# Block 0 in two halves of 256 tokens, with its loads reordered, in a causal mix followed by two feed-forward layers

### What does this kernel compute?

```python
w = softmax(weight_gen, axis=-1)                       # 7 taps for each token and head
x_pad = concatenate([zeros((B, 6, D)), x], axis=1)     # causal halo of 6 rows
out = einsum('bshk,bskhg->bshg', w, x_unf)             # x_unf: the 7 last rows of each token
h = out @ w_in1;  x2 = (h * sigmoid(h)) @ w_out1       # FFN1, SiLU
h = x2 @ w_in2
g = (a0 + a1*h + a2*h**2 + a3*h**3) / (1 + |b0|*|h| + |b1|*h**2 + 1e-6)
return g @ w_out2                                      # FFN2, rational gate
```

### What was edited?

Block 0 is taken in two halves of 256 tokens (two of its four rows per partition): mix, transposes, splits, FFN1 and gate run over all 8 steps for half 0 and then again for half 1, with `in_proj` on 256 columns and `out_proj` on two of four token groups. `w_in1` arrives in two lots, columns of steps 0 and 1 first, and each lot is split into its high parts when it has landed. The halo rows are loaded next to `x` without a wait for a memset; the zero rows at the two batch starts are set on DVE; the taps of blocks 1 and of 2 to 15 are loaded after the weights of FFN1. Block 1's load of `x` waits for the second half of block 0's mix. From block 1 on the program is as before, with counts shifted by one. Cut to its core:

```diff
+        WIN_LOADS = [[(0, 2), (2, STEPS)], [(0, STEPS)]]
-        WIN_CUTS = [[(0, 1), (1, 4), (4, STEPS)], [(0, STEPS)]]
+        WIN_CUTS = [[(0, 2), (2, 5), (5, STEPS)], [(0, STEPS)]]
+        HALF = NT // 2
...
         @block.sync
             load_taps(0)
             sp.dma_start(xc[:, HALO * D:], x_rows[:, 0:J * D]).then_inc(s_x, 16)
-            load_taps(1)
-            sp.wait_ge(s_zero, 1)
             for e in range(BATCH):
                 lo, hi = e * BPART + 1, (e + 1) * BPART
                 sp.dma_start(xc[lo:hi, 0:HALO * D], x_rows[lo - 1:hi - 1, (TPP - HALO) * D:]).then_inc(s_x, 16)
-            sp.dma_start(raw[0][:, 0:F], w_in1[0:P, :]).then_inc(s_win[0], 16)
-            for q in range(2):
-                sp.dma_start(raw[0][q * DB:(q + 1) * DB, F:2 * F], w_in1[P:D, :]).then_inc(s_win[0], 16)
+            for load in range(len(WIN_LOADS[0])):
+                load_win(0, w_in1, load)
             sp.dma_start(wout[0][:, :, :], w_out1.rearrange("(f p) d -> p f d", p=P)).then_inc(s_wout[0], 16)
+            load_taps(1)
             load_taps(2)
...
-            sp.wait_ge(s_attn, 2)
+            sp.wait_ge(s_attn, 4)
             sp.dma_start(xc[:, back * D:], x_rows[:, 0:(ROWS - back) * D]).then_inc(s_x, 16)
...
         @block.tensor
+            def transpose_half(h):
+                if h == 0:
+                    pe.wait_ge(s_ident, 2)
+                else:
+                    pe.wait_ge(s_x1_hi, 3)
+                    pe.wait_ge(s_x1_lo, 3)
+                pe.wait_ge(s_attn, 2 * h + 2)
+                transpose_in(attn, x1_psum(0), s_t1, [h])
+            def in1_half(h, i):
+                n = h * STEPS + i
+                if h == 0:
+                    pe.wait_ge(s_win_lo, win_lo_count(i))
+                when(pe, s_silu, n - 1)
+                in_proj(0, hidden1(0, i), i, s_in1, (s_x1_hi, s_x1_lo, h) if i == 0 else None, half(h))
+            def out1_half(h, i):
+                pe.wait_ge(s_silu, h * STEPS + i + 1)
+                out_proj(0, y1, g1[:, i % 2, :], i, s_out1, js=[2 * h, 2 * h + 1])
...
-            pe.wait_ge(s_ident, 2)
-            transpose_x1(0)
-            pe.wait_ge(s_win_hi, 2)
-            in1(0, 0)
-            pe.wait_ge(s_wout[0], 16)
+            def first_half():
+                transpose_half(0)
+                in1_half(0, 0)
+                for i in range(STEPS):
+                    if i == 1:
+                        pe.wait_ge(s_wout[0], 16)
+                    if i > 0:
+                        out1_half(0, i - 1)
+                    if i == STEPS - 1:
+                        transpose_half(1)
+                    if i < STEPS - 1:
+                        in1_half(0, i + 1)
+                out1_half(0, STEPS - 1)
+                in1_half(1, 0)
+            first_half()
             body(0)
...
         @block.scalar
+            def silu_half(h, i):
+                m = h * STEPS + i
+                act.wait_ge(s_in1, m + 1)
+                when(act, s_out1, m - 1)
+                gate = g1[:, i % 2, :].rearrange("p (q n) -> p q n", q=2)
+                nc.scalar.activation(gate[:, :, half(h)], hidden1(0, i)[:, :, half(h)], ACT.Silu).then_inc(s_silu, 1)
...
-            taps_exp(0)
-            act.wait_ge(s_const, 1)
-            split_win_hi(0)
-            split_hi(x1_psum(0), xa_hi[0], xb_hl[0], 0, s_t1, s_x1_hi)
-            taps_exp(1)
+            def first_half():
+                taps_exp(0)
+                act.wait_ge(s_const, 1)
+                split_win_hi(0, 0)
+                split_hi_half(0)
+                split_win_hi(0, 1)
+                silu_half(0, 0)
+                for i in range(1, STEPS):
+                    silu_half(0, i)
+                    if i == 2:
+                        taps_exp(1)
+                    if i == STEPS - 2:
+                        split_hi_half(1)
+            first_half()
             iterations(act, body)
...
         @block.vector
+            for e in range(BATCH):
+                dve.memset(xc[e * BPART:e * BPART + 1, 0:HALO * D], 0.0).then_inc(s_zero, 1)
             taps_dve(0, False)
             taps_dve(0, True)
             for lot in range(len(MIX_LOTS) - 1):
-                mix(0, lot)
+                mix(0, lot, [0, 1])
             split_win_lo(0, 0)
-            taps_dve(1, False)
-            split_lo(x1_psum(0), xa_hi[0], xa_lo[0], xb_hl[0], 0, s_x1_hi, s_x1_lo)
+            split_lo_half(0)
             split_win_lo(0, 1)
             split_win_lo(0, 2)
+            for lot in range(len(MIX_LOTS) - 1):
+                mix(0, lot, [2, 3])
+            taps_dve(1, False)
             taps_dve(1, True)
+            split_lo_half(1)
             iterations(dve, body)
```

More of the change, by code:

```diff
@@ L114, in causal_mix_then_two_ffn_kernel @@
         s_taps = [sem(f"s_taps{n}") for n in (0, 1, 2)]
-        s_win = [sem(f"s_win{n}") for n in (1, 2)]
+        s_win = [[sem("s_win1_first"), sem("s_win1_rest")], [sem("s_win2")]]
         s_wout = [sem(f"s_wout{n}") for n in (1, 2)]
@@ L237, in causal_mix_then_two_ffn_kernel, with half @@
         HK = H * K
-        WIN_CUTS = [[(0, 1), (1, 4), (4, STEPS)], [(0, STEPS)]]
+        WIN_LOADS = [[(0, 2), (2, STEPS)], [(0, STEPS)]]
+        WIN_CUTS = [[(0, 2), (2, 5), (5, STEPS)], [(0, STEPS)]]
+        HALF = NT // 2
+        def half(h):
+            return slice(h * HALF, (h + 1) * HALF)
         def win_lo_count(i):
@@ L247, in load_x @@
             def load_x(b):
-                when(sp, s_attn, b * 2)
+                sp.wait_ge(s_attn, b * 2 + 2)
                 sp.dma_start(xc[:, :], x_rows[:, bass.ds((b * J - HALO) * D, ROWS * D)]).then_inc(s_x, 16)
@@ L258, in load_taps, with load_win @@
                 sp.dma_start(tf[:, lo * HK:hi * HK], wg_rows[:, lo * HK:hi * HK]).then_inc(s_taps[lot], 16)
+            def load_win(n, w, load):
+                first, last = WIN_LOADS[n][load]
+                cols = slice(first * 2 * P, last * 2 * P)
+                a, b = raw[n][:, 0:F], raw[n][:, F:2 * F]
+                sp.dma_start(a[:, cols], w[0:P, cols]).then_inc(s_win[n][load], 16)
+                for q in range(2):
+                    sp.dma_start(b[q * DB:(q + 1) * DB, cols], w[P:D, cols]).then_inc(s_win[n][load], 16)
             tf = late_g[:, edge[0]:edge[1]]
@@ L282, in _ @@
                 sp.dma_start(xc[lo:hi, 0:back * D], x_rows[lo - 1:hi - 1, (TPP - back) * D:]).then_inc(s_x, 16)
-            sp.dma_start(raw[1][:, 0:F], w_in2[0:P, :]).then_inc(s_win[1], 16)
-            for q in range(2):
-                sp.dma_start(raw[1][q * DB:(q + 1) * DB, F:2 * F], w_in2[P:D, :]).then_inc(s_win[1], 16)
+            load_win(1, w_in2, 0)
             sp.dma_start(wout[1][:, :, :], w_out2.rearrange("(f p) d -> p f d", p=P)).then_inc(s_wout[1], 16)
@@ L296, in _ @@
         def _(pool):
-            pool.memset(xc[:, 0:HALO * D], 0.0).then_inc(s_zero, 1)
             pool.memset(q0col[:, :], Q0).then_inc(s_const, 1)
@@ L311, in _, with transpose_in, in_proj @@
         def _(pe):
-            def transpose_in(src, dst, done):
-                for j in range(J):
+            def transpose_in(src, dst, done, pairs=range(J // 2)):
+                for j in [2 * c + q for c in pairs for q in range(2)]:
                     at = (j % 2) * 2 * P
                     nc.tensor.transpose(dst[:, 0, j * P:(j + 1) * P], src[:, j // 2, at:at + P], ident[:, :])
-                for c in range(J // 2):
+                for c in pairs:
                     last = nc.tensor.transpose(dst[:, 1, c * P:(c + 1) * P], src[:, c, P:P + 2 * DB], ident[:, :])
                 last.then_inc(done, 1)
-            def in_proj(n, h, i, done, split=None):
+            def in_proj(n, h, i, done, split=None, cols=slice(0, NT)):
                 pairs = [(win_a_hi[n], xa_hi[n]), (win_a_lo[n], xa_hi[n]), (win_a_hi[n], xa_lo[n]),
@@ L338, in in_proj, with out_proj @@
                         f = 2 * i + q
-                        last = nc.tensor.matmul(h[:, q, :], w[:, f * P:(f + 1) * P], v[:, :],
+                        last = nc.tensor.matmul(h[:, q, cols], w[:, f * P:(f + 1) * P], v[:, cols],
                                                 start=(c == 0), stop=(c == len(pairs) - 1))
                 last.then_inc(done, 1)
-            def out_proj(n, y, g, i, done, halves=None):
+            def out_proj(n, y, g, i, done, halves=None, js=range(J)):
                 for q in range(2):
@@ L348, in out_proj @@
                     f = 2 * i + q
-                    for j in range(J):
+                    for j in js:
                         last = nc.tensor.matmul(
@@ L354, in out_proj @@
                 last.then_inc(done, 1)
+            def transpose_half(h):
[15 more added lines that the diff above has]
+                out_proj(0, y1, g1[:, i % 2, :], i, s_out1, js=[2 * h, 2 * h + 1])
             def transpose_x1(b):
-                when(pe, s_silu, b * STEPS - (1 if only1(b - 1) else 0))
-                pe.wait_ge(s_attn, b * 2 + 2)
```

(111 more changed lines are left out.)

### What did one profiled run look like?

How to read it: one execution, slowest core, us unless ns; L and a number is a source line. 1 busy time by engine, 2 the same in 40 slices (tenths; PEclk the granted TensorE clock), 3 DMA queues, 4 the chain that set the end, 5 groups by cost and what they waited for, 6 DMA issues and landing times.

```text
span 1327.3 us, 18041 instructions
## 1 busy us (share of the span) xinstructions
PE 1284.5 (97%) x6848; PEld 1170.4 (88%) x6848; DVE 1193.9 (90%) x1149; ACT 1009.5 (76%) x1012; POOL 1.7 (0%) x8
## 2 busy tenths in 40 slices
PE   2999999999999999999999999999999999999888
PEld 2888999999999999999999999999999999999777
DVE  6979898989989899898999989899898999987997
ACT  3467877877877877877877877877877877878975
POOL 0000000000000000000000000000000000000000
PEclk9999999999999999999999999999999999999989
DMA  9400000000000000000000000000000000000000
GB/s 255 106 6 4 28 12 30 12 30 0 12 30 12 30 0 12 30 12 30 12 30 0 12 30 12 30 0 13 28 12 30 12 30 0 12 0 13 1 0 24
DMA packets 10373, 31.46 MB, mean 24 GB/s; under 512 B 1013, under 2 KB 5491, under 8 KB 9713
## 3 DMA queue, kind: packets, MB, share of 16 engines
q1 hardware_dynamic: 10352, 31.19, 7.6%
HBM read 24.89 MB, written 6.29 MB: 23 GB/s over the span
## 4 chain that ended last, share of the span: by engine, by line
PE 92%; ACT 3%; DVE 2%; issue 1%; DMA 1%; SPq 0%; DVEq 0%; ACTq 0%
PE y L350 48%; PE h L339 42%; DMA num<-in_moe_w_in_dram 1%; DVE den L654 1%; PE y L317 1%; PE h L317 0%; ACT inv L515 0%; ACT L482 0%; DVE num L637 0%; ACT num L500 0%; PE y L339 0%; ACT g L482 0%; DVE den L661 0%; DVE num L645 0%; PE y L319 0%
## 5 line engine op out<-in xcount | busy, mean ns | idle before, releaser
L350 PE MATMUL y<-wout,g 128*128 128x192 f32 x2048 | 353.6, 326 | 1.5 <-ACT g L482 1.5
L350 PEld LDWEIGHTS y<-wout,g 128*128 128x128 f32 x2048 | 338.0, 190 | 10.7 <-ACT g L482 1.9
L350 PE MATMUL y<-wout,num 128*128 128x192 f32 x1920 | 331.7, 326 | 1.7 <-DVE num L673 1.5
L350 PEld LDWEIGHTS y<-wout,num 128*128 128x128 f32 x1920 | 315.2, 190 | 2.4 <-DVE num L673 1.8
L482 ACT ACTIVATE g<-h 128x1024 f32<-128x1024 f32 x128 | 131.4, 1027 | 168.1 <-PE h L339 161.7
L637 DVE TENSOR_TENSOR num<-num,sq 128x1024 f32<-128x1024 f32 x128 | 156.4, 1222 | 68.2 <-ACT num L500 68.2
L339 PE MATMUL h<-x_a_hi,win_a_hi 128*128 128x512 f32 x504 | 176.8, 432 | 11.1 <-DVE num L645 6.0
L490 ACT ACTIVATE sq<-h 128x1024 f32<-128x1024 f32 x124 | 126.7, 1022 | 66.5 <-PE h L339 66.0
L661 DVE SCALAR_TENSOR_TENSOR den<-den,inv 128x1024 f32<-128x1024 f32 x127 | 150.0, 1218 | 27.7 <-ACT inv L520 27.7
L654 DVE SCALAR_TENSOR_TENSOR den<-sq,babs,den 128x1024 f32<-128x1024 f32 x128 | 163.6, 1278 | 1.7 <-ACT den L507 1.2
L645 DVE SCALAR_TENSOR_TENSOR num<-h,aneg,num 128x1024 f32<-128x1024 f32 x124 | 158.9, 1282 | 3.0
(11 more groups left out here) (82 smaller groups left out, 1043.3 us busy)
## 6 DMA issues: line engine op xcount, KB each, us to landing
late_g<-in_x_dram SPq DMA_DIRECT2D x14, 960.0 KB
out_dram<-y2s SPq DMA_DIRECT2D x15, 384.0 KB, 2.3
wout<-in_moe_w_out_dram SPq DMA_DIRECT2D x2, 1536.0 KB, 22.7
late_g<-in_weight_gen_dram SPq DMA_DIRECT2D x1, 1568.0 KB, 23.5
num<-in_moe_w_in_dram SPq DMA_DIRECT2D x1, 1024.0 KB, 10.6
num<-in_moe_w_in_dram SPq DMA_DIRECT2D x2, 512.0 KB, 14.7
den<-in_moe_w_in_dram SPq DMA_DIRECT2D x1, 1024.0 KB, 11.9
den<-in_moe_w_in_dram SPq DMA_DIRECT2D x2, 512.0 KB, 17.4
```

Of the source, the lines that this page charges most:

```text
L350: last = nc.tensor.matmul(y[:, j // 2, (j % 2) * D:(j % 2 + 1) * D], g[:, q * NT + j * P:q * NT + (j + 1) * P], wout[n][:, f, :], start=(f ...
```

### How fast was the old version?

| | |
|---|---|
| time, median of 3 runs | 1326.1 us (1324.23 to 1329.01) |
| profiled execution: its span | 1327.3 us |
| PE busy | 1284.5 us (97%) |
| DVE busy | 1193.9 us (90%) |
| ACT busy | 1009.5 us (76%) |
| chain that ended last, by engine | PE 92%, ACT 3%, DVE 2% |
| 0 to 30 us of the span | PE busy 6.46, DVE 19.82, ACT 8.48 us |
| 30 to 60 us | PE 28.51, DVE 28.60, ACT 15.75 us |
| 60 to 80 us | PE 18.75, DVE 11.44, ACT 7.10 us |
| DMA share of 16 engines, 0 to 30 / 30 to 40 / 50 to 60 us | 0.93 / 1.03 / 0.00 |

### Faster or slower?

| | before | after |
|---|---|---|
| median of the runs | 1325.41 us (1324.23 to 1329.01, 4 runs) | 1339.92 us (1337.49 to 1344.23, 4 runs) |
| profiled execution: its span | 1327.3 us | 1342.4 us |
| PE's first FFN1 product | 25.06 us | 19.10 us |
| first gate of block 0 | 29.70 us | 25.43 us |
| block 1's transposes on PE | 63.08 us | 78.64 us |

What follows compares the result with a forecast made beforehand. PE, busy 97%, bounds the kernel through when it enters block 1, which DVE gates as much. Some 12 us for DVE's late start, less 1.3 us of out-projection, was given as net +10.4: 1336.5 us, range 1330 to 1342.

Steps and rivals of the forecast that it cites:

- the late start of DVE's work: Before block 1: DVE's mix and late taps begin about 46 us instead of 33.55, adding some 12 us to the mix's end.
- a shorter rest on PE: After block 1's transposes: half as much of the last out-projection remains on PE, giving back 1.3 us of 2.60.
- block 1's mix gates block 1 as much as PE does: At block 1's transposes: they start at 62.86 us, 0.11 us after DVE ends the mix at 62.75.
- DVE's 29.2 us of work do not change: DVE's block 1 mix and late taps, before block 1's transposes: nearly 29.2 us without a gap, unchanged in length.
- the first gate comes near 25 us: Block 0, half 0: w_in1's bulk lands near 20.6 us, then ACT copies (2.9 us) and loads a table (1.28).
- 16 us of half steps on PE: Block 0 on PE: six half products in and seven back precede half 1's transposes, which come at 41 us or later.
- a 3 us stall at the exponential of block 1's taps: After block 0's third gate: ACT's exponential waits for DVE to end the second half-mix, put at 3 us.
- DVE idles until about 46 us: Before block 1's mix: half 1's low split stands ahead in DVE's program, so DVE waits; the mix began at 33.55 before.
- The way to a time that is not slower: Block 0: gates about 8 us earlier, DVE's late start hidden in PE's idle time, 1324 us; faster 0.07, within 0.3% 0.08.

### Why was the prediction right, and where it was short?

The main cause, as forecast: the changed kernel makes DVE wait, 11.98 us in the trace, for the transposes of block 0's second half before it may begin block 1's mix and the softmax of the late taps (those of blocks 2 to 15). That work takes 29.2 us and begins 15.75 us later than before, and PE, itself 8.3 us later than before, waits 7.29 us more for it at block 1's transposes. Two runs show the cause from both sides. Holding DVE's late work by a bare wait in the unchanged kernel took 1342.4 us against 1326.45, a loss of 1.17% (0.84 to 1.5%), as much as the change's 1.14%; PE lost it in a wait of 14.82 us for a gate, which stood behind ACT's exponential of the late taps, and not at block 1's transposes. In the changed kernel, moving the first part of DVE's late work ahead of the wait, and ACT's exponential of the late taps forward with it, took 1331.34 us and brought the loss down to 0.35% (0.15 to 0.54%). Those last 4.6 us are not explained by any run.

The prediction added 12 us for the late start of DVE's work and took 1.3 off for a shorter rest on PE, which it gave as 10.4 us in all. By its own figures the sum is 10.7 us (11.15 with the start at 46 instead of 33.55 us). The forecast was 1336.5 us and the median 1339.92; the two terms below that were mis-sized erred the same way, by 3 to 4 us and by 1.1, and the range was wide enough for both. Point by point:

- That block 1's mix gates block 1 as much as PE does, and that DVE's 29.2 us of work do not change: right. It measured 29.2 us after, too.
- That the first gate comes near 25 us because the bulk of `w_in1` still lands near 20.6: right; the landing was 21.2 and the gate 25.43 us.
- That 16 us of half steps on PE and a 3 us stall at the exponential of block 1's taps stand before half 1's transposes: right; the half steps are 16.2 us by the chain's rows and the stall was 2.86 us. With block 1's tap maximum found before the second half-mix the stall was gone and 0.88% (0.61 to 1.14%) of loss was left, so it is not the main term.
- That DVE idles until about 46 us was the first mis-sized term: it idled until 48.2, and the mix began at 49.30. Half 1's transposes came at 47.19 us instead of about 44. The first product back began at 26.17, 1.1 us after the gate time taken. After the 2.86 us stall PE also ran for a while at a mean granted clock of 0.70, between its two levels, 1.2 and 2.4 GHz, where ten passes of 256 columns took 2.13 instead of 1.19 us; from the stall to half 1's transposes it took 1.6 us more than in a run where the same stall was followed by full pace (10.45 against 8.88 us). The windows of the changed kernel (stretch, its length, busy us and count of PE, PEld, DVE, ACT, POOL, then PEclk, DMA share, GB/s) show the clock low there and back behind it:

```profile
36.70:42.40 5.70, 5.66 (x28) 5.66 (x29) 0.00 (x0) 1.07 (x2) 0.00 (x0) 0.70 1.00 295
42.40:47.60 5.20, 5.20 (x39) 5.02 (x37) 0.00 (x0) 0.60 (x1) 0.00 (x0) 1.00 0.98 185
```

- That 1.3 us come back because less of the last out-projection remains was the second: from block 1's transposes to block 0's second transposes took 9.56 us instead of 9.80, so only 0.24 came back. Before, PE's out-projection ended that stretch at 71.71 us, with DVE's work done 0.72 us earlier; in the changed kernel the chain runs over DVE's low split of `w_in2` (2.29 and 2.28 us, as before), so a shorter out-projection could free 0.7 us at most. Sum: 15.56 us at block 1's transposes less 0.24 is 15.3; the spans differ by 15.1.
- The way to a time that is not slower counted on gates 8 us earlier. They came 4.3 us earlier (25.43 instead of 29.70), though PE's first product came 6 us earlier: the second lot of weights, three quarters of them, is copied ahead of the first gate.

That the reordered loads cost part of it is not excluded: alone, on the unchanged kernel, they measured 0.23% (-0.02 to 0.49%). Their trace, of one of the shorter of nine runs, reaches block 1 no later than before.

ACT's switches between exponential and gate are part of the stalls. Each table load took 1.28 us in the trace, and the next gate began 1.31 us after the exponential ended. The Trainium skill, page "ScalarE: Activation LUTs", section "What ACT_TABLE_LOAD costs", gives 1283 ns for the load, which agrees, and about 2.66 us for a switch with its drain, of which this trace shows no second half; the measured 1.31 us decides here.

### What carries over to other kernels?

Before splitting a first stage so that an engine can start sooner, list what each in-order engine has queued behind the second part's waits. Here FFN1 did start 6 us sooner, but a short split that depended on the end of the first half stood ahead of 29 us of DVE work that the next block needed. Work that depends on nothing late goes ahead of the wait, and its partner on the other engine must move too: with DVE's part moved alone, DVE waited 7.43 us for ACT and the kernel still took 1338.43 us.

### What did the runs show of the hardware?

- The last of `w_in1` landed at times that differed by 2.5 us between executions of four kernels with the same loads in the same order: ACT's copy of the second lot, which waits for the landing, began at 18.72, 18.86, 19.85 and 21.26 us. The unchanged order differed too (20.72 us, and 18.76 in the run with DVE held). These runs were not all on one chip, and none shows whether the chip or the execution makes the difference. Differences of that size between single traces mean nothing without a common mark.
- After its 7.29 us wait at block 1's transposes PE came back at the lower clock: the mean granted clock was 0.54 from 78.6 to 82.6 us, and the same four transposes took 1.09 us after it, and 0.60 us in the run where it did not wait there.
- Stalls of the same length did not bring the same clock. After the 2.86 us stall at 36.74 us the clock was 0.70; after one of 2.94 us later in the same execution (at 63.61 us), and after the 2.85 us stall in the run with DVE's part moved alone, it read 1.00, and ten passes of 256 columns took 1.3 us from the first's start to the next product, against 2.4. A price for a stall that is read from one trace can be off by that.
